# Reordering the program head and moving ScalarE's weight split by one step of a pair

### What is the reference?

```python
scores = scale * q @ k.T                      # 2 x 8 heads, 576 positions, 64 channels
cum = cumsum(maximum(s, 0), axis=-1)
scores = where(causal, -1e9, scores + minimum(-(cum[:, :, :, None] - cum[:, :, None, :]), 0))
attn = softmax(scores)                        # max subtracted, sum + 1e-9
x = (attn @ v), heads side by side            # 1152 x 512
e = argmax(x @ w_gate); g = softmax(x @ w_gate)[e]
x = g * (relu(x @ w1[e]) @ w2[e])             # each row by its own expert, 8 experts
p = domain_probs / (sum(domain_probs) + 1e-9)
out = sum over 4 experts of p[:, e] * (relu(x @ u1[e]) @ u2[e])
```

### What was edited?

On the sync engine the load of the first weight piece is issued ahead of the wait for the broadcast gates, instead of behind it and the second pair's q and k. On TensorE the transposes of the cumulated gates come ahead of the 32 dummy matmuls, which move behind the wait for VectorE's padding; the second batch has 16 of them instead of 44. On ScalarE the two halves of a weight piece are split at the ends of steps 1 and 2 of each pair, instead of steps 0 and 1, so hi_done comes at the end of step 2. GpSimd's part is as it was.

```diff
--- before.py
+++ after.py
@@ -386,9 +386,9 @@
                 for pl in range(2):
                     load_cum_pair(sp, it, pl)
             load_v(0, 0, wait=False)
+            load_piece(sp, w1, w2, 0, 0)
             sp.wait_ge(cum_loaded[0], 16)
             load_qk(0, 1, wait=False)
-            load_piece(sp, w1, w2, 0, 0)
             load_v(0, 1, wait=False)
             sp.wait_ge(m["consts"], 20)
             for hh in range(2):
@@ -733,9 +733,9 @@
             def split_first(it, n):
 
                 pl, at = unit(n)
-                if at not in (0, 1):
+                if at not in (1, 2):
                     return
-                if at == 0:
+                if at == 1:
                     if isinstance(it, int):
                         act.wait_ge(stage_full[it % 2 * 2 + pl], it // 2 * 16 + 16)
                     else:
@@ -743,10 +743,10 @@
                         act.wait_ge(stage_full[2 + pl], 16)
                         alone(act)
                 n_ = PIECE // 2
-                at_ = pl * PIECE + (at == 1) * n_
+                at_ = pl * PIECE + (at == 2) * n_
                 ins = sc.activation(w_hi[0][:, bass.ds(it * (2 * PIECE) + at_, n_)],
                                     stages[:, bass.ds(it % 2 * (2 * PIECE) + at_, n_)], ACT.Copy)
-                if at == 1:
+                if at == 2:
                     ins.then_inc(m["hi_done"], 1)
 
             iterations(step, 3, act)
@@ -1281,7 +1281,6 @@
                 for _ in range(times):
                     te.matmul(bank[1][:, 0:P], ident_bf[:, :], mask[:, :], start=True, stop=True, skip_group_check=True)
 
-            keep_clock(32)
             pe.wait_ge(m["cum_ready"], 1)
             for i in range(NT):
                 R = ROWS[i]
@@ -1289,8 +1288,9 @@
             last.then_inc(m["cumT_done"], 1)
 
             pe.wait_ge(m["pads_zeroed"], PADS)
+            keep_clock(32)
             pe.wait_ge(m["cum_col_ready"], 2)
-            keep_clock(44)
+            keep_clock(16)
 
             def scores(it, u):
```

### Where does the old version spend its time?

The page is one execution under the profiler, slowest core; times in us unless marked ns, Lnnn a source line. Parts: engine busy times, 40 slices in busy tenths (PEclk is TensorE's granted clock), DMA queues, the critical chain, the costliest instruction groups (busy, mean ns, idle before and its releaser), DMA issues.

```text
span 688.2 us, 12717 instructions
## 1 busy us (share of the span) xinstructions
PE 660.5 (96%) x4576; PEld 595.3 (87%) x4577; DVE 461.6 (67%) x1091; ACT 302.0 (44%) x704; POOL 288.3 (42%) x273
## 2 busy tenths in 40 slices
PE   5899999779999999999999999999999999999996
PEld 4677777669999999999889989988998899899885
DVE  4688888837888888759466556656654765566463
ACT  2778887336778766625133133313322331333120
POOL 4688778162222222134241453155225424531515
PEclk9899999899999999999999999999999999999999
DMA  6635506258787676611010110011012102110003
GB/s 206 236 111 182 182 23 204 100 168 266 239 259 250 227 235 224 207 62 31 30 39 24 62 62 31 31 62 62 25 37 62 36 27 62 61 31 1 1 0 139
DMA packets 30090, 73.98 MB, mean 107 GB/s; under 512 B 5584, under 2 KB 5584, under 8 KB 30032
## 3 DMA queue, kind: packets, MB, share of 16 engines
q1 hardware_dynamic: 28128, 66.84, 29.7%
q0 software_dynamic: 1584, 5.15, 2.1%
q10 hardware_dynamic: 320, 1.22, 0.6%
HBM read 65.64 MB, written 7.55 MB: 106 GB/s over the span
## 4 chain that ended last, share of the span: by engine, by line
PE 80%; DVE 4%; POOL 4%; issue 4%; DMA 3%; ACT 2%; SPq 0%; DVEq 0%; POOLq 0%; ACTq 0%
PE wide L1570 27%; PE bank L1540 16%; PE bank L1419 7%; PE wide L1540 6%; PE wide L1433 6%; PE bank L1421 3%; PE wide L1435 3%; POOL bias L571 3%; PE bank L1494 2%; DMA stages<-in_moe_w 2%; PE bank L1356 2%; PE bank L1340 2%; PE wide L1308 1%; PE wide L1494 1%; ACT probs L712 1%
## 5 line engine op out<-in xcount | busy, mean ns | idle before, releaser
L1260 DVE SCALAR_TENSOR_TENSOR acc<-wide,p,acc 128x512 f32<-128x512 f32 x135 | 101.3, 750 | 72.6 <-PE wide L1570 72.6
L571 POOL TENSOR_TENSOR bias<-cum_bc,cum_col 64x64 f32<-64x64 f32 (+4 forms) x80 | 63.5, 802 | 29.6 <-ACT probs L712 24.3
L640 POOL TENSOR_TENSOR wr1l<-stages,wr1h 128x1024 fp32r<-128x1024 f32 x8 | 19.2, 2403 | 103.4 <-ACT wr1h L789 103.4
L640 POOL TENSOR_TENSOR wr0l<-stages,wr0h 128x1024 fp32r<-128x1024 f32 x7 | 16.8, 2404 | 101.3 <-ACT wr0h L789 101.3
L1570 PE MATMUL wide<-wr0h,hT0l 128*128 128x512 f32 x144 | 56.1, 389 | 0.0
L1570 PE MATMUL wide<-wr0h,hT0h 128*128 128x512 f32 x144 | 56.1, 389 | 0.0
L1570 PE MATMUL wide<-wr1h,hT1h 128*128 128x512 f32 x144 | 56.1, 389 | 0.0
L1570 PE MATMUL wide<-wr1h,hT1l 128*128 128x512 f32 x144 | 56.0, 389 | 0.0
L1570 PE MATMUL wide<-wr0l,hT0h 128*128 128x512 f32 x144 | 56.0, 389 | 0.0
L1570 PE MATMUL wide<-wr1l,hT1h 128*128 128x512 f32 x144 | 56.0, 389 | 0.0
L952 DVE CUSTOM_DVE_ANT_0 bias<-wide,bias 64x64 f32<-64x64 f32 (+4 forms) x80 | 37.0, 485 | 20.8 <-PE wide L1313 13.1
(11 more groups left out here) (304 smaller groups left out, 2112.5 us busy)
## 6 DMA issues: line engine op xcount, KB each, us to landing
stages<-in_moe_w SPq DMA_DIRECT2D x96, 512.0 KB, 4.3
cum_bc<-cum_dram SPq DMA_DIRECT2D x6, 576.0 KB, 8.2
x_rows<-x_slots SPq DMA_DIRECT2D x7, 384.0 KB, 4.5
v_nat<-in_v SPq DMA_DIRECT2D x8, 320.0 KB, 3.0
q_raw<-in_q SPq DMA_DIRECT2D x8, 288.0 KB, 4.1
k_raw<-in_k SPq DMA_DIRECT2D x8, 288.0 KB, 4.8
cum_bc<-cum_dram ACTq DMA_DIRECT2D x2, 576.0 KB, 4.7
x_dram<-x_nat SPq DMA_DIRECT2D x1, 1024.0 KB, 5.8
```

The source lines that it names most:

```text
L571: g.tensor_tensor(bias[u % BIASES][0:R, 0:K], cum_bc[0:R, bass.ds((4 * odd + 2 * pl + hh) * S, K)], cum_col[0:R, i, bass.ds(it * 4 + (2 * ...
L640: g.tensor_tensor(wr[r % 2][1][:, W2AT:ROUND_W], stage[slot], wr[r % 2][0][:, W2AT:ROUND_W].bitcast(F32), ALU.subtract).then_inc(m["w2_lo" ...
L1260: ins = ve.scalar_tensor_tensor(out=acc[:, t, :], in0=y, scalar=p_, in1=acc[:, t, :], op0=ALU.mult, op1=ALU.add)
```

### How fast was the old version?

| | |
|---|---|
| median of three runs | 691.26 us (689.08 to 693.23) |
| the profiled execution's own time | 690.1 us |
| its span in the trace | 688.2 us |
| mean granted clock of TensorE, share of full speed | 0.989 |
| TensorE busy | 660.5 us (96%) |
| VectorE busy | 461.6 us (67%) |
| ScalarE busy | 302.0 us (44%) |
| GpSimd busy | 288.3 us (42%) |
| longest idle of GpSimd before a line | bias L571, 29.6 us, of it 24.3 us released by ScalarE's exponents L712 |
| mean DMA rate | 107 GB/s |

### Did it help?

Change in run time: +1.8%.

The changed kernel takes 703.42 us, the median of 4 runs (702.97 to 705.12), beside 691.92 us for the kernel before. The ratio is 1.0184, with an interval of 1.0157 to 1.021: 1.8% slower, about 12.7 us at 691.3 us, and 11.5 us by the two medians. The profiled execution took 705.12 us, with a span of 703.2 us, 15.0 us more than the span before; it is the slowest of the four runs, so the two profiles differ by more than the medians do.

A forecast was written before the change was run, and what follows sets the result against it. The prediction took the attention stage to be bound by who waits for whom within a pair: seven pairs at 1.6 us less 2 us from the head, 691.3 + 9.2 = 700.5 us, range 691 to 708; slower 0.75.

The forecast's parts named there:

- GpSimd's wait: Attention pairs: GpSimd's first quarter waits for hi_done, 2.6 us later, and everything behind moves by about 2.5 us.
- The slack: End of a pair: GpSimd's last bias tile ends at 95.92, VectorE's maximum reading it starts at 96.21, 0.29 us slack.
- The size per pair: Attention: the last unit comes about 2 us later, ScalarE freer in step 0 returns some, leaving 1.6 us per pair.
- The head: Program start: second step's exponents start 2 to 3 us earlier, counted as 2 us since the piece shares DMA engines.
- The sum: Whole kernel: seven pairs at 1.6 us are 11.2 us, less 2 us from the head, added to 691.3 us.
- the 688.5 us for a change without the pairs' loss: Whole kernel: the time forecast if only the head's gain is left; no chance of its own given.
- strongest counter: Attention pairs: TensorE sets the length, GpSimd catches up in idle time between pairs; 688.5 us, no chance of its own.

### Why the forecast of a slower kernel was right, and which terms were off

**The main cause.** GpSimd runs its instructions in order, and the first quarter of the low part of the weights stands in front of the bias tile of unit 7 of each pair. That quarter waits for ScalarE's signal, which the change moved from the end of step 1 to the end of step 2. In the trace after GpSimd stands 22.1 us in front of it, 2.6 to 3.3 us a pair, and a pair takes 15.68 us instead of 13.74 us. With the late split alone the kernel took 706.24 us (ratio 1.023); with everything but the late split it took 690.73 us (ratio 1.001).

**The wait, not ScalarE's work.** The prediction named GpSimd's wait. The rival was that ScalarE's own 0.6 us at step 2 pushed the copies behind it. With 8 of 1024 columns and the signal at step 2, ScalarE's work there is 0.19 us, GpSimd still waits 19.2 us, and the ratio is 1.0204. With ScalarE's halves left late and GpSimd's quarters moved behind its last bias tile, the wait and the loss are gone (690.97 us, ratio 1.0012).

**The slack.** The prediction read that the last bias tile of a pair was ready 0.29 us ahead of the maximum that reads it, a slack against a delay of 2.6 us. (From its own rows the delay is 2.75 us: the half would end at 92.65 instead of 89.90.) The delay did come through nearly whole: it is 2.69 us, the last maximum comes 2.17 us later in its pair, and the next pair 1.97 us later. But the 0.29 us were no slack. After the change, where the maximum stands idle until the tile is there, it starts 0.30 us behind the tile's end, and in each of six pairs this distance is the same before and after to 0.01 us (0.17 to 0.53 us). So the tile was just in time already. VectorE itself had only just come free as well (the maximum ahead of this one ran from 95.40 to 96.16, this one started at 96.21), and with the tile made 0.8 us earlier, by moving the quarters, the pairs did not get shorter (13.97 us). That is why the same engine could lose time and not gain any.

**The size per pair.** Forecast 1.6 us, measured 1.94 us (15.68 - 13.74). I had counted that ScalarE, freer in step 0, would give some back. It gave nothing back: the exponents of step 1 start 3.36 us after the pair's first maximum before and 3.48 us after it now, since ScalarE waits 0.60 us for TensorE in its place. Half a microsecond came from elsewhere: the first 576-wide bias tile took 1.66 us before, where VectorE split a k beside it (1.01 us for 0.73), and 1.15 us after, where GpSimd's wait had moved it clear of that.

**The head.** The new head is the early load of the first piece, with the transposes ahead of fewer dummy matmuls. Forecast: a gain of 2 us. The second pair starts at 27.16 and 27.92 in two profiles of the new head with the split where it was, and at 29.20 and 28.13 in two of the old head: 1.1 us between the means, and the single pairs of profiles give 0.2 to 2.0 us. In the changed kernel the second pair starts only 0.4 us earlier, at 28.83, since the first pair pays for the late split too: from the exponents of step 1 to the second pair it takes 11.4 us, and 10.2 and 10.3 us in the two profiles with the split where it was. The early piece costs part of the gain. It loads while the gates are stored and broadcast: the store took 3.8 us instead of 1.9, and the broadcast was issued at 8.28 instead of 6.36. In all six profiles with the piece ahead it was issued at 7.8 to 8.3 us, in all six without at 6.1 to 6.4 us. The second pair's q and k, issued only when the broadcast has landed, went out at 13.09 instead of 10.62, and ScalarE then waits 1.88 us for k instead of 1.86 us for the piece. Taken alone, the piece ahead of the gates gave a ratio of 1.0003 and the transposes ahead of fewer dummies 0.9988.

**The sum.** Forecast 700.5 us, measured 703.42 us. The sum uses the head's gain twice: it lets it pay for the first pair's late split, counts seven pairs, and then takes the 2 us off once more. Eight pairs at 1.6 us less 2 us are 10.8 us, or 702.1 us. (Nor does the 688.5 us for a change without the pairs' loss follow from its terms: 691.3 - 2 is 689.3.) In the two profiled executions the attention is 13.6 us longer (forecast 9.2 us), of which six pairs give 6 x 1.94 = 11.6 us, the head and the first pair -0.4 us, and from the first maximum of the last pair to the end 2.3 us (18.9 us before, 21.2 us after, with the same wait in it). The stages behind add 1.4 us: the first expert takes 2.9 us longer, where TensorE's clock was granted at 0.50 at its start, and the stretch from the attention's end to its turned rows is 1.2 us shorter (14.20 for 15.41 us). The forecast had nothing for either.

Granted clock in the first expert of the kernel after (window, us, PE busy, PEclk, DMA share, GB/s); the kernel before has 1.00 in all windows from 145 to 175 us, its whole first expert:

```profile
160.00:165.00 5.00, 4.55 (x17) 0.50 0.54 190
165.00:170.00 5.00, 5.00 (x32) 0.84 0.47 158
```

0.50 is the lower of the two levels, 1.2 GHz. The first expert took 178.20 - 158.32 = 19.88 us from rows turned to rows turned, and 17.01 us in the kernel before, where the clock did not fall.

**The way to the other side.** The prediction's strongest counter, that TensorE sets the pair and GpSimd catches up between pairs, has a true half: the pair before got no shorter with GpSimd's last bias tiles earlier. But GpSimd does not catch up: from the second pair on, its waits for exponents are 18.8 us before and 18.8 us after, so nothing of the 19.5 us of new waiting there came out of the old.

### What carries over to other kernels?

Side work that shares an in-order engine with work of the main path should not wait there: look at what stands behind it in program order, and compare the delay of its signal, here 2.7 us, with the slack of the next tile. A short distance between a tile's end and its reader's start, here 0.29 us, can be the hand-over alone and no slack at all. If the producer has to be late, move the consumer's place too, which was free here (ratio 1.0012). And a load that is issued early enough to be ready can delay the transfers that the path waits for: here the broadcast of the gates was issued 1.4 to 2.2 us later.

### What did the runs show of the hardware that was not expected?

A gain in one stage was eaten in the next, where TensorE's clock was lower. With the new head alone the rows of the first expert were turned 3.4 us earlier than before (142.55 for 145.93); the granted clock was 0.50 at 145 to 150 us, the level of 1.2 GHz, the first expert took 20.07 instead of 17.01 us, and the second expert's rows were turned at 162.62 and 162.94. The twelve profiles of this case sort by one thing that TensorE did just before. Each has idle time ahead of or among the dummies in front of the first expert (matmuls whose results nothing reads). In the five in which two dummies followed it, the first expert took 18.6 to 20.1 us; in the seven in which eight or more followed it, 17.0 to 17.3 us. The length of the idle time doesn't sort them: 0.67 us of it went with 18.60 us, and 2.15 us with 17.01 us. With 16 dummies and the new head, ten followed it, the clock was 1.00 from 145 us on in both kernels, and these two kernels were 0.2% faster than the kernel before (0.9977 and 0.9981). The same 16 on the old head, where all eight had followed it already, gave nothing (ratio 1.0012). This is a pattern of one profile for each kernel and no proof of a cause; why the idle time falls where it does stays open.

GpSimd's 448-wide bias tile took 1.53 us where VectorE's operation L914, which reads q and its high part, started beside it, and 0.93 us in the same pair where no such operation ran. It is 1.52 to 1.55 us in all six pairs of the kernels before and after where the two start together. The 576-wide tile took 1.66 us beside L920, which reads k and its high part, and 1.15 us without; L920 itself took 1.01 and 0.73 us, so both engines lost time. The Trainium skill, page "GPSIMD Engine Reference", section "1. Specifications", says that GpSimd shares its SBUF interfaces with VectorE, with contention where a VectorE instruction has two SBUF inputs. The traces agree, by these durations: L914 and L920 each read two tiles from SBUF, the core's on-chip memory.
